# The rows that TensorE streams padded to 2,048 bytes, each on a whole 64-byte line; a norm matrix moved

### What is the reference?

```python
qn = q / (np.linalg.norm(q, axis=1, keepdims=True) + 1e-06)
kn = k / (np.linalg.norm(k, axis=1, keepdims=True) + 1e-06)
s = kn.transpose(0, 2, 1) @ qn / tau           # 256 x 256 per batch
a = softmax(s)                                 # over the last axis
x = v @ a                                      # 12,032 x 256
h = x @ w_in                                   # 256 x 2,048
x = (h - np.tanh(h)) @ w_out                   # 2,048 x 256
gate = 1 / (1 + exp(-(x @ w_gate)))            # 256 x 1,536
x = (gate * (x @ w_val)) @ w2_out              # 1,536 x 256
```

### What does the change do?

The rows of `xp` and `gp` get a pitch of LINE = 512 float32, 2,048 bytes, of which the first 502 are used as before. `after` takes a unit to round to, and `gp` starts on a multiple of 64. `xp` stays at 119,936. All rows of `xp` then start 1,152 bytes past a multiple of 2,048, and all rows of `gp` (from 189,120) 704 bytes past one; both are multiples of 64. The padding takes 22 x 40 + 8 x 40 bytes, and with rounding the constants start at 225,824. To make room, `q_diag` leaves the constants for place 1 of `wo` (`WO + 2048`), where `load_win1(0)` will later load its piece; so that load gets a wait for `q_scale_ready` to reach 2. The tiles behind `xp` move: `raw` to 164,992, `stmp` to 173,024, `work` to 177,056, `out_sb` to 205,504; their rows keep the pitch of 2,008 bytes. The last of the first `w_in` pieces (`win_at`) follows `xp`'s slot 10. No instruction is added, removed or put in another place on any engine, apart from that one wait on SyncE; shapes and types of all operands stay.

```diff
-        def after(offset, size):
-            return (offset + size + 31) // 32 * 32
-
+        def after(offset, size, unit=32):
+            return (offset + size + unit - 1) // unit * unit
+
+        LINE = 512
         ROW = N * 4
...
-        RAW = after(XP, 11 * 2 * ROW)
+        RAW = after(XP, 11 * 2 * LINE * 4)
         STMP = after(RAW, 2 * CK * ROW)
         WORK = after(STMP, 2 * ROW)
-        GP = after(WORK, 6 * ROW)
-        OUT = after(GP, 4 * 2 * ROW)
+        GP = after(WORK, 6 * ROW, 64)
+        OUT = after(GP, 4 * 2 * LINE * 4)
...
-        xp = at("xp", [P, 11, 2, N], F32R, XP)
+        xp = at("xp", [P, 11, 2, LINE], F32R, XP)[:, :, :, 0:N]
...
-        gp = at("gp", [P, 4, 2, N], F32R, GP)
+        gp = at("gp", [P, 4, 2, LINE], F32R, GP)[:, :, :, 0:N]
...
-        q_diag = at("q_diag", [P, CK, P], F32, CONST + 3072)
-        norm = at("norm", [P, 2, CK], F32, CONST + 4096)
+        norm = at("norm", [P, 2, CK], F32, CONST + 3072)
...
-        win_at = [WORK + 2048 * n for n in range(4)] + [OUT + 2048 * n for n in range(3)] + [XP + 10 * 2 * ROW]
+        win_at = [WORK + 2048 * n for n in range(4)] + [OUT + 2048 * n for n in range(3)] + [XP + 10 * 2 * LINE * 4]
...
         a_t1 = at("a_t1", [P, CK, C], F32, WO)
+        q_diag = at("q_diag", [P, CK, P], F32, WO + 2048)
...
             def load_win1(n):
+                if n == 0:
+                    sp.wait_ge(q_scale_ready, 2)
                 if n >= 3:
```

More of the change, by code:

```diff
@@ L113, in attention_moe_kernel @@
         ones = at("ones", [P, P], F32, CONST + 2560)
-        q_diag = at("q_diag", [P, CK, P], F32, CONST + 3072)
-        norm = at("norm", [P, 2, CK], F32, CONST + 4096)
[L116 to L119, removed]
+        norm = at("norm", [P, 2, CK], F32, CONST + 3072)
+        norm_x = at("norm_x", [P, 2, CK], F32, CONST + 3104)
+        stat = at("stat", [P, 3, CK], F32, CONST + 3136)
+        warm = at("warm", [P, 1], F32, CONST + 3168)
+        tau_sb = at("tau_sb", [P, 1], F32, CONST + 3200)
         QK_SLOTS = 4
```

### What does the profiler show before the change?

The page is one execution under the profiler, slowest core; times in us unless marked ns, Lnnn a source line. Parts: engine busy times, 40 slices in busy tenths (PEclk is TensorE's granted clock), DMA queues, the critical chain, the costliest instruction groups (busy, mean ns, idle before and its releaser), DMA issues.

```text
span 2218.0 us, 27816 instructions
## 1 busy us (share of the span) xinstructions
PE 2203.0 (99%) x9653; PEld 1824.4 (82%) x9653; DVE 1422.3 (64%) x2143; ACT 1311.8 (59%) x2202; POOL 316.8 (14%) x471
## 2 busy tenths in 40 slices
PE   9999999999999999999999999999999999999999
PEld 7788888888888888888888888888888888888887
DVE  4676666666765655666656777767776565566654
ACT  4666666566665564555556656656666555555554
POOL 0441121211560000000044000000066000000000
PEclk9899999999999999999999999999999999999999
DMA  8101211111120010110111101101112001011000
GB/s 295 51 10 63 69 39 66 48 64 64 39 66 21 18 38 0 38 38 1 62 38 52 38 1 38 38 1 38 57 40 65 30 8 38 1 38 38 1 19 19
DMA packets 56795, 93.58 MB, mean 42 GB/s; under 512 B 4432, under 2 KB 40528, under 8 KB 56656
## 3 DMA queue, kind: packets, MB, share of 16 engines
q1 hardware_dynamic: 56656, 91.82, 12.5%
HBM read 67.14 MB, written 24.66 MB: 41 GB/s over the span
## 4 chain that ended last, share of the span: by engine, by line
PE 98%; DMA 1%; DVE 0%; ACT 0%; POOL 0%; issue 0%; SPq 0%; ACTq 0%; DVEq 0%
PE ring L338 51%; PE acc L338 41%; PE acc L518 2%; PE ring L518 2%; PE ring L583 1%; PE acc L542 0%; PE acc L583 0%; DMA raw<-x_kept 0%; DMA qk_raw<-k 0%; POOL w L478 0%; DVE work L1178 0%; ACT out_sb L955 0%; PE ring L551 0%; POOL wo L486 0%; SPq L349 0%
## 5 line engine op out<-in xcount | busy, mean ns | idle before, releaser
L338 PE MATMUL ring<-xp,w 128*128 128x502 f32 x5040 | 1299.2, 392 | 2.1 <-DVE work L1178 2.0
L338 PEld LDWEIGHTS ring<-xp,w 128*128 128x128 f32 x5040 | 950.8, 189 | 202.0 <-DVE work L1178 3.8
L338 PE MATMUL acc<-gp,wo 128*128 128x502 f32 x4032 | 1050.3, 390 | 0.7 <-DVE gp L1224 0.4
L338 PEld LDWEIGHTS acc<-gp,wo 128*128 128x128 f32 x4032 | 761.0, 189 | 160.8 <-DVE gp L1224 1.2
L1178 DVE TENSOR_TENSOR work<-ring,work 128x502 f32<-128x502 f32 x240 | 163.3, 681 | 263.0 <-PE ring L338 261.5
L933 ACT ACTIVATE gp<-work 128x502 fp32r<-128x502 f32 x144 | 90.1, 626 | 329.9 <-DVE work L1204 329.9
L1170 DVE TENSOR_TENSOR ring<-ring,work 128x502 f32<-128x502 f32 x240 | 165.3, 689 | 178.1 <-PE ring L338 174.2
L1224 DVE TENSOR_TENSOR gp<-work,gp 128x502 fp32r<-128x502 f32 x240 | 167.5, 698 | 102.4 <-ACT gp L933 92.1
L1229 DVE TENSOR_TENSOR gp<-work,gp 128x502 fp32r<-128x502 f32 x240 | 165.5, 689 | 103.5 <-ACT gp L941 103.5
L864 ACT ACTIVATE work<-ring 128x502 f32<-128x502 f32 x240 | 141.4, 589 | 120.0 <-PE ring L338 113.9
L858 ACT ACTIVATE ring<-ring 128x502 f32<-128x502 f32 x240 | 137.5, 573 | 21.9 <-PE ring L338 1.1
(11 more groups left out here) (100 smaller groups left out, 1602.5 us busy)
## 6 DMA issues: line engine op xcount, KB each, us to landing
raw<-v_t SPq DMA_DIRECT2D x24, 502.0 KB, 5.1
x_kept<-out_sb SPq DMA_DIRECT2D x24, 502.0 KB, 3.0
raw<-x_kept SPq DMA_DIRECT2D x24, 502.0 KB, 5.0
out_t<-out_sb SPq DMA_DIRECT2D x22, 502.0 KB, 3.2
wo_raw<-w_out SPq DMA_DIRECT2D x28, 256.0 KB, 3.1
qk_raw<-q SPq DMA_DIRECT2D x24, 256.0 KB, 2.6
qk_raw<-k SPq DMA_DIRECT2D x24, 256.0 KB, 2.9
qk_raw<-q SPq DMA_DIRECT2D x15, 384.0 KB, 3.8
```

The costliest lines, as they stand in the source:

```text
L338: ins = nc.tensor.matmul(out, w[c][a], x[c][d], start=first and n == 0, stop=last and n == len(terms) - 1, skip_group_check=True)
```

### How fast was the old version?

| | us |
|---|---|
| median of three runs | 2215.8 (2214.74 to 2218.2) |
| the profiled execution | 2221.07 |
| its span, first to last instruction | 2218.0 |
| TensorE matmuls busy | 2203.0 (99%), 9,653 records |
| weight loads busy | 1824.4 (82%) |
| VectorE / ScalarE / GpSimd busy | 1422.3 / 1311.8 / 316.8 (64% / 59% / 14%) |
| mean granted TensorE clock | 0.996 |

### What did the forecast say?

The prediction took TensorE's own pace as the bound. Gains of 5.7 us (wide matmuls) and 11.1 us (narrow) summed to 16.8 us, taking the median from 2215.8 to 2199.0 us, range 2182 to 2219.

### What happened to the run time?

Run time went down by 0.78%.

The changed kernel takes 2200.1 us (median of six runs, 2198.5 to 2200.4) against 2216.3 of before on the same chip: a ratio of 0.9922, with a 95% interval of 0.9912 to 0.9931. The forecast was 2199.0 from 2215.8. So the size came out, and the sum behind it did not, as the two tiles' matmuls show.

The account below looks back on a forecast made before the run.

Parts of the forecast that it names:

- The bound: Whole kernel: TensorE's own pace sets the time, busy 2203.0 of 2218.0 us; no other engine and no DMA does.
- The floor and all that there is to gain: Quad matmuls: against a 375 ns record derived from score matmuls, all 9,072 are late, 139 us in all.
- rival (a): All quad matmuls: the stall goes altogether, 2077 us, or half-way, 2142; chance 0.09.
- Step (1): 5,040 wide matmuls: all take the mean record of `xp` slot 0's even-pair class, 389.46 ns, gaining 5.7 us.
- Step (2): 4,032 narrow matmuls: all take the mean record of `gp` slot 2's HI row, 386.70 ns, gaining 11.1 us.
- The sum: Whole kernel: wide gain 5.7 plus narrow gain 11.1 makes 16.8 us, median from 2215.8 to 2199.0.
- The signs: TensorE's records after: wide median near 389 to 390 ns, narrow near 386 to 387, greatest class, 398, gone.
- LO rows like HI rows: Wide and narrow matmuls: mean records measured on HI rows are assumed for LO rows too.
- Rival (b): Quad matmuls: only a finer grid counts, LO rows become like HI rows, 7 us gained, 2209; chance 0.10.
- Rival (d): Quad matmuls: rows fall in step with the weights and collide, 21 us slower, 2237; chance 0.08.
- The wait, the other engines: `load_win1(0)`'s wait costs nothing, `q_diag` being read 337 us earlier; VectorE and ScalarE changes of a few ns stay covered.
- The four groups: `xp` rows: records fall into groups near 392, 384, 392 and 389 ns by the piece of weights loaded.

### Why was the prediction right, and where it was not?

**The bound.** Right: no wait took the pace's place, and time moved with TensorE's distance from start to start in every one of the full kernels above.

**The floor and all that there is to gain.** Wrong. The 15 ns over a record of 375 were read as stall. At least 13.3 ns were there in each such matmul at every number of columns tried, and the rows of before cost 5.75 ns over the 222.5 that this makes for 502 columns. So 9,072 x 5.75 = 52 us were to be had by this estimate, 44 us were shown, and not 139; no run came near rival (a). The step that failed is to take the floor from matmuls of another kind: the score matmuls, at 216 ns for 256 columns, spend about two cycles on a column, and whatever takes the 13.3 ns does not show there.

**Step (1), the wide matmuls.** Right in sign, wrong in size: 5.7 us forecast, 21.7 measured. The model was the class of `xp` slot 0, which stood at a record of 389.5 in the kernel before. After, the same row with the same weights has 386.8, and 385.3 once `gp` is on its place. The step took 389.5 as what this place gives, and the class mean held the disturbance of the packed rows around it.

**Step (2), the narrow matmuls.** Wrong in sign: 11.1 us gain forecast, 2.9 loss measured. `gp` slot 2's HI row had the same place modulo 256 as all `gp` rows now, and a record of 386.7; the rows now have 390.8. The step took a place's mean as its own property, and it is that of a place among its neighbours. The place is in fact a poor one against the weights: 226.7 ns in a stretch by itself, 3.3 more than 128 past a multiple of 256.

**The sum.** 16.8 us forecast, 16.2 measured. The two terms were off by 16 and 14 us, in opposite directions, and nothing in the argument makes such errors cancel. That the sum came out is luck. The signs named for it did not show: the wide median, forecast at 389 to 390, was 385, and the narrow one, forecast at 386 to 387, was 392.

**LO rows like HI rows.** Right: after, LO records average 388.3, HI 388.5. Rival (b) had the LO rows come down to the HI rows and nothing else change, 2209 us. The HI records fell too, from 389.3, the time is 2200, and the kernel with all rows 16 bytes on, where it should hold as well, takes 2215. Its 16-byte lines (the Trainium skill, SBUF — State Buffer, "SBUF: two separate sides") don't explain the classes: 16 bytes on costs 5.6 ns in a stretch with every row on such a line, and 8 bytes on costs nothing.

**The argument against rival (a)**, that a second matmul on the same row is no faster, looked only at one neighbour. It excluded a carry-over between unlike rows that does exist.

**Rival (d)** was wrong in its mechanism: rows on the weights' place modulo 256 are the fastest found, and distances 0 and 1,024, suspected of collisions, have the same records as 512 and 1,536 (385.5, 385.3, 385.4 and 385.5 ns for 0, 512, 1,024 and 1,536, wide matmuls of the kernel with `gp` on 896). But a padded layout can be slower than the packed one: 32 bytes on it takes 2267 us.

**The wait, the other engines.** Right: `q_diag` is read at 737 us and the first load follows at 1070.5 us; VectorE and ScalarE at work change the stretches by 0.2 ns at most.

**The four groups.** The four recorded distances to the weights within the forecast (392, 384, 392, 389) did not come back as four groups: in the changed kernel the wide records at these distances average 386.0, 386.9, 386.7 and 386.6. So they were not properties of the distance alone.

### What carries over to other kernels?

Where TensorE streams float32r rows back to back as here, choose the address of each moving row against that of the weights: here the same place modulo 256 bytes for both, over all rows that take turns, gave 2% for nothing but padding and placing. Padding to a whole line without looking at that got less than half of it, and padding one of the two tiles got 7 us or nothing. Price such a thing by a stretch of nothing but that matmul at the new addresses: class means read from a mixed stream carry their neighbours with them. Run the stretch more than once and after different ones, since the same addresses ran at two paces here, and time the full kernel as well: no stretch foretold the 2267 us with 32 bytes.

### What did the runs show of the hardware?

- From start to start, a float32r matmul of 256, 320, 384 or 512 columns takes its columns at 2.4 GHz plus 13.3 ns; with 448, 480, 496 and 508 columns it measured 16.0 to 16.6 ns over them, with 502 on the best place 14.2.
- The pace on the best place is the same 256, 512 and 1,024 bytes on, and moves with the weights' place as with the rows'. Rows 16, 24, 32 and 56 bytes on cost 4.6 to 5.6 ns, 160 bytes 6.7, 40, 64, 96, 128, 192 and 224 bytes 3.2 to 3.4, 8 and 48 bytes nothing.
- A matmul's pace depends on the rows streamed around it: one row with the same weights had records of 389.5, 396.5, 386.8 and 385.3 ns in four kernels.
- One set of addresses can run at 223.4 or at 233.3 ns. The slow pace followed a stretch of 384 columns with 32 columns of weights both times that there was one, and came twice without it; what starts it is open. In the fastest kernel, one record in 8,828 is at 395 ns or more.
- Open as well: what the 13.3 ns are, why 256 bytes, why the paces lie 8 cycles apart, and why `gp` rows 736 past a multiple of 2,048 reach 239.8 ns in the kernel while no stretch reaches that.
